# A guarded empty pass over TensorE's attention loop, and earlier warming matmuls

### Which function is being tuned?

```python
for t in range(S):
    y[:, :, t] = np.einsum('bhd,bhde->bhe', rt, state)
    Sa = np.einsum('bhde,bhe->bhd', state, at)
    state_decay = state * wt[:, :, None, :] - np.einsum('bhd,bhe->bhde', Sa, bt)
    state = state_decay + np.einsum('bhd,bhe->bhde', vt, kt)
...
x = _moe_ref(x=x, **moe_kwargs)        # Fourier mix, norm, MLP c
return _moe2_ref(x=x, **moe2_kwargs)   # token mix, MLP d
```

### What does the change do?

TensorE's loop starts one turn earlier. The body is cut into parts: seven of four units, "ut" alone, "tokk", and "m3"; every part but "tokk" stands under a condition on the loop counter, which leaves it out in the first turn. So the first turn consists of jumps and of "tokk" of group 0. The waits for the clears and the constants now stand right before that "tokk", and, in the branch of the first part, ahead of every later turn. "tokk" waits for "kt" in every turn, and "n8" gets an empty turn. The warming matmuls are 30 instead of 22, and wait only for the tile "warm" and the bank "pr".

```diff
@@ -40,8 +40,9 @@
 
 BANKS = {"abk": (True, 0), "upd_k": (True, 1), "y_s": (True, 0), "ru": (True, 1), "rv": (True, 0), "tokd": (True, 1), "m3": (True, 1), "nn0": (False, 0), "n2": (False, 0), "n2t": (False, 1), "m1": (False, 0), "n4": (False, 1), "n4t": (False, 0), "m2": (False, 0), "n8": (False, 1), "xsd": (False, 1), "ut": (False, 0), "tokb": (False, 0), "tokk": (False, 1), "y_k": (True, 0), "y_b": (True, 0), "upd_b": (True, 1)}
 PORT_AFTER = {"kt": ("suff", 0), "mt0": ("decay", 1), "xs2": ("y", -2)}
-EMPTY = {"m3": 1, "ut": 2, "du0": 1, "r": 2, "res1": 1, "du1": 1, "rv": 2, "cp": 2, "res2": 1, "ru": 2, "du2": 1, "vb": 2, "res3": 1, "u": 1, "xsd": 1}
-WARM = 22
+EMPTY = {"m3": 1, "ut": 2, "du0": 1, "r": 2, "res1": 1, "du1": 1, "rv": 2, "cp": 2, "res2": 1, "ru": 2, "du2": 1, "vb": 2, "res3": 1, "u": 1, "xsd": 1, "n8": 1}
+PARTS = [ORDER_PE[c:min(c + 4, 29)] for c in range(0, 29, 4)] + [(ORDER_PE[29],), ORDER_PE[30:]]
+WARM = 30
 FIRST = 1
 STATE_ONLY = ("upd_k", "upd_b", "xt", "vb")
 EXTRA = {name: max(0, -ahead - FIRST) for name, ahead in ORDER_PE}
@@ -110,7 +111,8 @@
     e_in = [sem(f"e_in{i}") for i in range(NE)]
     stored = following.stored
     rest_cleared, first_xs = sem("rest_cleared"), sem("first_xs")
-    restart_in, consts_in, cleared, eye_done = sem("restart_in"), sem("consts_in"), sem("cleared"), sem("eye_done")
+    restart_in, consts_in, eye_done = sem("restart_in"), sem("consts_in"), sem("eye_done")
+    warmed, cleared = sem("warmed"), sem("cleared")
     filled = {x: sem(f"filled_{x}") for x in FILLED}
     done = {x: sem(f"done_{x}") for x in DONE}
     ready = {x: sem(f"ready_{x}") for x in READY}
@@ -167,7 +169,7 @@
 
     xv = x_dram.rearrange("b (i t) (q f) -> b i q t f", t=C, q=2)
     NSTORE = 4 * 16
-    CLEARED, REST_CLEARED = 6 + 5, 6 + 11
+    CLEARED, REST_CLEARED = 5 + 4, 6 + 11
     NIN = 3 * 16
 
     def store(eng, n, b, signal=None):
@@ -226,7 +228,7 @@
 
     @blk.gpsimd
     def _(gp):
-        nc.gpsimd.memset(warm[:, :], 1.0).then_inc(cleared, 1)
+        nc.gpsimd.memset(warm[:, :], 1.0).then_inc(warmed, 1)
         nc.gpsimd.memset(restart_p[:, :], 0.0).then_inc(cleared, 1)
         for x in (xt[0], xt[1], xs, u):
             nc.gpsimd.memset(x[:, :, :], 0.0).then_inc(cleared, 1)
@@ -292,6 +294,7 @@
     def _(act):
         for dst, src in ((eye[:, :], "eye"), (ident[:, :], "ident"), (block[:, :], "block"), (masks[:, :, :].rearrange("p i c -> p (i c)"), "masks")):
             act.dma_start(dst, consts[src]).then_inc(consts_in, 16)
+        act.wait_ge(warmed, 2)
         act.wait_ge(cleared, CLEARED)
         for x in (r_raw[:, 0, :, :], r_raw[:, 1, :, :], r_raw[:, 2, :, :], ut[:, :, :]):
             nc.scalar.copy(x, u[:, :, :]).then_inc(rest_cleared, 1)
@@ -364,7 +367,8 @@
 
     @blk.vector
     def _(dve):
-        for x in (pr, pairs[0], pairs[1]):
+        nc.vector.memset(pr[:, :, :], 0.0).then_inc(warmed, 1)
+        for x in pairs:
             nc.vector.memset(x[:, :, :], 0.0).then_inc(cleared, 1)
         for x in singles:
             nc.vector.memset(x[:, :], 0.0).then_inc(cleared, 1)
@@ -498,10 +502,8 @@
             for _ in range(count):
                 nc.tensor.matmul(pr[:, 0, :], warm[:, 0:P], warm[:, :], start=True, stop=True, skip_group_check=True)
 
-        pe.wait_ge(cleared, CLEARED)
+        pe.wait_ge(warmed, 2)
         keep_busy(WARM)
-        pe.wait_ge(consts_in, 64)
-        pe.wait_ge(eye_done, 1)
         for x in ("va", "vb", "r", "cp"):
             if x in EMPTY:
                 pe.sem_inc(ready[x], amount(x) * EMPTY[x])
@@ -712,7 +714,7 @@
                     took(n, a, last, ("m2", 1))
                 last.then_inc(filled["ut"], 1)
             if name == "tokk":
-                if n == 0:
+                if n is None:
                     pe.wait_ge(ready["kt"], 1)
                 take(n, "n8", -1)
                 for a in range(HA):
@@ -727,14 +729,23 @@
                     last = mm(out[tok_half(par ^ b), b, a * C:a * C + C], nn[3][q, j, :], mt[2][q, j, :])
                 last.then_inc(filled["m3"], 1)
 
-        for g in range(FIRST):
-            for name, ahead in ORDER_PE:
-                if g + ahead >= 0:
-                    unit(name, g + ahead)
-        pe.wait_ge(rest_cleared, REST_CLEARED)
-        with pe.Fori(FIRST, NG + 1):
-            for name, ahead in ORDER_PE:
-                unit(name)
+        def begin():
+            pe.wait_ge(cleared, CLEARED)
+            pe.wait_ge(rest_cleared, REST_CLEARED)
+            pe.wait_ge(consts_in, 64)
+            pe.wait_ge(eye_done, 1)
+
+        with pe.Fori(FIRST - 1, NG + 1) as g:
+            for c, part in enumerate(PARTS):
+                if part == (("tokk", 0),):
+                    begin()
+                    unit("tokk")
+                    continue
+                with pe.If(g > FIRST - 1):
+                    if c == 0:
+                        begin()
+                    for name, ahead in part:
+                        unit(name)
         for g in range(NG + 1, NG - min(a for _, a in ORDER_PE)):
             for name, ahead in ORDER_PE:
                 if g + ahead < (NG - 1 if name in STATE_ONLY else NG):
```

### Where does the old version spend its time?

How to read it: one execution, slowest core, us unless ns; L and a number is a source line. 1 busy time by engine, 2 the same in 40 slices (tenths; PEclk the granted TensorE clock), 3 DMA queues, 4 the chain that set the end, 5 groups by cost and what they waited for, 6 DMA issues and landing times.

```text
span 985.1 us, 48376 instructions
## 1 busy us (share of the span) xinstructions
PE 950.2 (96%) x21380; PEld 907.1 (92%) x21380; DVE 498.1 (51%) x940; ACT 349.1 (35%) x758; POOL 300.9 (31%) x361
## 2 busy tenths in 40 slices
PE   6899999999999979999999999999999999999998
PEld 4788889898888868899999999999999999999998
DVE  4476767676776557765443333445833223323322
ACT  3365655566566533332221112232322112212211
POOL 6455565656556527706100000026600000000000
PEclk9899999999999979999999999999999999999999
DMA  5368666668666435302200000001100000000000
GB/s 164 104 190 282 189 201 199 202 212 253 191 208 193 134 116 170 122 1 60 68 1 0 0 0 0 0 0 55 40 1 22 20 0 20 20 20 7 13 20 20
DMA packets 50367, 86.52 MB, mean 88 GB/s; under 512 B 6320, under 2 KB 29872, under 8 KB 50320
## 3 DMA queue, kind: packets, MB, share of 16 engines
q1 hardware_dynamic: 48704, 81.80, 26.6%
q0 software_dynamic: 880, 3.69, 1.2%
q10 hardware_dynamic: 736, 0.48, 0.2%
HBM read 70.21 MB, written 7.86 MB: 79 GB/s over the span
## 4 chain that ended last, share of the span: by engine, by line
PE 91%; issue 3%; POOL 2%; SPq 1%; DMA 1%; DVE 1%; ACT 0%; POOLq 0%; DVEq 0%; ACTq 0%
PE d_bank L1540 14%; PE d_bank L1554 13%; PE c_bank L1540 11%; PE pp L477 11%; PE c_bank L1554 11%; PE pr L477 8%; PE ps L477 4%; PE f_bank L1248 3%; PE f_bank L1218 3%; POOL at L260 2%; PE t_bank L1689 2%; PE t_bank L1676 2%; PE ps L673 1%; PE ps L533 1%; PE c_pre L1524 1%
## 5 line engine op out<-in xcount | busy, mean ns | idle before, releaser
L1456 ACT ACTIVATE d_h_hi<-d_bank 128x384 fp32r<-128x384 f32 x96 | 47.1, 491 | 197.3 <-PE d_bank L1540 197.3
L1493 DVE SCALAR_TENSOR_TENSOR d_h_lo<-d_bank,d_h_hi 128x384 fp32r<-128x384 f32 x96 | 53.5, 558 | 75.2 <-ACT d_h_hi L1456 75.2
L1554 PE MATMUL d_bank<-w_lo,d_h_hi 128*128 128x320 f32 x288 | 89.0, 309 | 0.0
L1554 PE MATMUL d_bank<-w_hi,d_h_lo 128*128 128x320 f32 x288 | 89.0, 309 | 0.0
L1554 PE MATMUL d_bank<-w_hi,d_h_hi 128*128 128x320 f32 x288 | 89.0, 309 | 0.0
L1456 ACT ACTIVATE c_h_hi<-c_bank 128x384 fp32r<-128x384 f32 x80 | 37.5, 489 | 143.1 <-PE c_bank L1540 143.1
L1554 PE MATMUL c_bank<-w_hi,c_h_hi 128*128 128x320 f32 x240 | 74.8, 312 | 0.0
L1554 PE MATMUL c_bank<-w_hi,c_h_lo 128*128 128x320 f32 x240 | 74.1, 309 | 0.0
L1554 PE MATMUL c_bank<-w_lo,c_h_hi 128*128 128x320 f32 x240 | 74.1, 309 | 0.0
L1505 DVE TENSOR_TENSOR d_o<-d_bank,u_all 128x320 f32<-128x320 f32 x24 | 11.8, 492 | 111.0 <-PE d_bank L1554 111.0
L1578 POOL TENSOR_TENSOR t_x_lo<-u_all,t_x_hi 128x320 fp32r<-128x320 f32 x6 | 5.1, 880 | 184.4 <-ACT t_x_hi L1573 184.4
(11 more groups left out here) (271 smaller groups left out, 2780.5 us busy)
## 6 DMA issues: line engine op xcount, KB each, us to landing
e_raw<-in_e SPq DMA_DIRECT2D x72, 256.0 KB, 4.3
r_raw<-in_c SPq DMA_DIRECT2D x24, 768.0 KB, 4.3
tok<-tok_of SPq DMA_DIRECT2D x24, 320.0 KB, 2.7
e_raw<-in_e SPq DMA_DIRECT2D x24, 260.5 KB, 4.2
va<-in_c SPq DMA_DIRECT2D x24, 160.0 KB, 2.5
vb<-in_c SPq DMA_DIRECT2D x23, 160.0 KB, 2.7
attention_out<-yout SPq DMA_DIRECT2D x92, 40.0 KB, 2.0
stage<-in_moe_w_ch POOLq DMA_DIRECT2D x4, 640.0 KB, 5.1
```

The lines of the kernel that those rows point to most:

```text
L1456: nc.scalar.activation(h_hi[:, m, :], bank[m % 4][:, 0:TW], ACT.Relu).then_inc(h_hi_done, 1)
L1493: nc.vector.scalar_tensor_tensor(h_lo[:, m, :], bank[m % 4][:, 0:TW], 0.0, h_hi[:, m, :].bitcast(F32), ALU.max, ALU.subtract).then_inc(h_l ...
L1554: last = nc.tensor.matmul(bank[4 + t % 2][:, 0:E], lhs, rhs, start=(m == 0 and i == 0), stop=(m == NM - 1 and i == 2))
```

### How long did it take before?

| What | Value |
|---|---|
| Median of three runs (lowest to highest) | 987.61 us (987.44 to 988.51) |
| The profiled execution's own time | 987.87 us |
| Its span in the profile | 985.1 us |
| Busy share of TensorE / VectorE / ScalarE / GpSimd | 96% / 51% / 35% / 31% |
| Chain that ended last, by engine | PE 91%, issue 3%, POOL 2% |
| The bank "pr" is cleared (VectorE, first clear) | ends at 1.96 us |
| The tile "warm" is set (GpSimd) | ends at 1.27 us |
| "kt" / "at" of group 0 are ready (GpSimd) | 11.27 / 13.53 us |
| DMA queue q8, kind "instruction" | 21 packets, 0.34 MB; 5 of them, 0.08 MB, in the first 40 us |
| TensorE's wait for "at" at the start of a pass (L260) | 4.6 us in all, 23 times, 0.3 us at the longest |

### Faster or slower?

Change in run time: +1.6%.

The changed kernel takes 1003.45 us (median of 4 runs, 1002.43 to 1005.31) against 987.53 us for the kernel before; the ratio is 1.0165, with a 95% interval of 1.0145 to 1.0185. The forecast was 983.6 us, faster, with a range of 978.5 to 991: it missed the direction.

What follows compares the result with a forecast made beforehand. The prediction took TensorE to bound the attention, so time saved in its first pass reaches the end. From 987.6 us it took off 6 us for the opening and added 2 us for conditions: 983.6 us, range 978.5 to 991.

Steps and rivals of the forecast that it cites:

- what the gaps of the first pass were: TensorE's first pass: gaps of 2.90, 1.78 and 1.75 us read as first loading of the loop's code.
- that the jumps would fetch most of the code while the warming matmuls still run: Opening: fetches only partly hidden by warming; first pass starts about 3 us later, 6 of 9.5 us remain gained.
- five fetches of some 3 us: Opening: about five code fetches, each estimated from the 2.90 us gap, ending near 17 us.
- where the conditions cost: Each of 24 passes: eight or more conditions, mostly covered by GpSimd's wait or queued matmuls; 2 us lost in all.
- The way to the other side that the forecast named: Seven uncovered conditions delay TensorE 0.08 us each, 13 us over 24 passes; kernel ends at 995 us; slower: 0.25.

### Why was the prediction wrong?

The main cause has two parts. First, the change costs TensorE 0.44 us at each of the 22 seams between passes behind the second one, 9.6 us: 0.21 us for two more semaphore instructions and 0.22 us for a copy of the loop counter and a compare. Second, its empty turn does not hide the loading of the code: the fetches take from 7.52 to 26.75 us, only 3.0 us of that beside the warming matmuls, the rest is one gap of 16.3 us, and the second pass starts 7.1 us later (43.47 instead of 36.39 us). Together that is 16.7 us at the start of the 24th pass; the medians differ by 15.9 us.

- **Right: what the gaps of the first pass were.** They were read as the first loading of the loop's code. With the empty turn they left the first pass, which fell from 22.71 to 15.36 us; with the empty turn alone taken back out they returned.

- **Wrong: that the jumps would fetch most of the code while the warming matmuls still run.** This step decided the sign of the opening. The forecast let five fetches of some 3 us begin early and end near 17 us, which puts their start near 2 us. Their number was right, and the size of three of them: 3.11 to 3.27 us. But TensorE came to the first of them only at 7.52 us, 5.5 us after the first warming matmul, and that one took 5.98 us; the last ended at 26.75 us, and the first pass started 14.4 us later than before instead of the 3 us forecast. By an estimate from these figures the late start makes 5.5 of the 9.75 us that were missed, the longer fetches the rest. With 8 warming matmuls instead of 30 the first fetch began at 3.15 us and took 5.70 us, the gap behind the warming was still 15.51 us, the second pass started at 37.35 us, and the kernel took 998.54 us. So most of the warming stood ahead of the fetches instead of covering them. Why the first fetch takes longer than the others stays open: its packet came within 1 us of the end of the warming in all five kernels with an empty turn, in two of them ahead of it (9.9 us against 10.03 us, 11.0 us against 11.51 us), and the loads of the inputs ran beside it in all five. The Trainium skill ("Runtime: NRT & Kernel Launch", section "Instruction fetch mechanics") says that a taken branch whose target lies outside the current window of two pages forces a fetch of that page before execution can continue; the trace agrees that execution stops for the fetch, as the jumps of this kernel with a packet took 3.11 us or more, and those without 0.22 to 0.36 us.

- **Not seen: that the old gaps already had a shadow.** Before, each fetch went on while TensorE worked off the matmuls of the piece it had, so gaps of 0.9 to 2.9 us remained of some 3 us. In the empty turn there is no work to put beside them but the last 3.0 us of the warming. With one long jump, which skips most pieces, 2.72 and 2.20 us of the long gap were left, but the gaps of 2.34, 1.80 and 1.80 us came back in the first pass, and the kernel still took 1002.08 us.

- **Not seen: half clock behind the gap.** In the long gap TensorE is idle, and the granted clock falls (0.69 of full from 10.5 to 16 us, 0.50 from 16 to 26.7 us); the first third of the first pass then runs at the lower of the two levels, 1.2 GHz. The columns are the stretch in us, its length, the busy times (instructions) of TensorE's matmuls and weight loads, VectorE, ScalarE and GpSimd, then the clock, DMA share and GB/s:

```profile
28.10:33.00 4.90, 4.89 (x148) 4.49 (x152) 1.29 (x2) 1.17 (x5) 2.42 (x2) 0.50 0.37 100
33.00:43.50 10.50, 9.82 (x572) 9.27 (x565) 4.15 (x12) 4.36 (x13) 5.47 (x6) 1.00 0.20 69
```

  The units of that stretch took 4.91 us, and 2.76 us in a later pass, which is enough for the pass to take 15.36 us and not a later pass's 13.7 us. Before, the first pass paid a like price behind its gaps (the clock was 0.50 from 29 to 35 us; an estimate of the price is 2.1 us, the 22.71 us less 13.23 us for a later pass and 7.35 us of gaps), so the lower clock moved more than it grew.

- **Wrong: where the conditions cost.** The forecast took the wait for GpSimd's "at" at the head of a pass (0.18 us) to cover what stands next to it, feared the seven conditions inside the pass, at 0.08 us each, and took off 2 us in all. It is the other way round. The seven cost nothing that shows: with 29 units under one condition a pass kept its 13.67 us. The seam has no cover: behind m3, the last unit of a pass, nothing is queued, and what TensorE's sequencer still has to do shows in full. It measured 0.64 us from the end of "at" to the first matmul, instead of 0.15 us.

- **Missed: four waits.** The change repeats four waits, satisfied since the first 12 us, at the head of each pass; the forecast gave them no price. They take two more semaphore instructions of 0.106 us each. Without them a pass fell from 13.68 to 13.48 us and the kernel to 998.35 us (2.5 us of it from a shorter opening); with them, but without the conditions and the empty turn, a pass took 13.44 us instead of 13.23 us. So the waits make 0.20 to 0.21 us of the 0.44 us, from both sides.

- **The other 0.24 us are nearly all one condition at the head of the pass.** The trace of the changed kernel has a copy of the loop counter there, 0.095 us, and the compare of the first part, 0.126 us to the start of the next instruction, together 0.22 us; the kernel without the empty turn has neither, and its pass is 0.24 us shorter. The compare of m3's part lies beside the matmuls ahead of m3. One more condition at the seam cost another 0.35 us a pass (1012.18 us), a compare of 0.124 us and a jump of 0.228 us. The Trainium skill ("Advanced Engine Details and Errata", section "Control Flow Timing") gives about 108 ns for a compare-and-branch; the 0.126 us found for the one at the seam is near it.

The way to the other side that the forecast named, seven conditions inside a pass at 0.08 us each and 995 us in all, thus had the right sign for the wrong reason: the loss came from the seam and from the opening.

### What carries over to other kernels?

A first pass over code that isn't loaded yet is paid for one piece after the other; running ahead through it only helps if the engine has queued work left that outlasts the fetches, so see when the engine gets to the first jump (here 5.5 us after the first of 30 warming matmuls), how much earlier work is then left (3.0 us, for 19.2 us of fetching), and what shadow the fetches already have. In a loop, ask of each wait, compare and jump whether matmuls are still queued ahead of it: inside a pass seven conditions cost nothing that showed here; at the seam, where the engine has run dry, four satisfied waits cost 0.20 us, and a condition 0.24 us, at each of 23 seams. One-time waits and conditions belong outside the loop, or at a place in it where the queue is full.

### What was not expected of the hardware?

- Waits that had been satisfied for hundreds of microseconds cost 0.20 us a pass where TensorE had nothing queued: four of them took two more semaphore instructions, 0.106 us each from the start of one to the next.
- The jumps ran ahead of the last warming matmuls, but not by much: with 30 of them the first jump onto code that was not loaded began 3.0 us before their end (7.52 us against 10.48 us), with 8 of them 2.5 us (3.15 us against 5.61 us). It took 5.98 and 5.70 us; most later ones took about 3 us, and a jump onto loaded code 0.22 us.
- A jump over 29 units did not load what it skipped: three instruction packets came up to the first pass (16.84 us), where the jumps from part to part brought six (28.11 us).
- A condition at the seam cost more than its compare: a copy of the loop counter (0.095 us) stood ahead of the compare (0.126 us), and a part that ended with a jump of its own paid 0.228 us for it.
